# Attention scores in three products of depth 64, on two halves of TensorE's rows

## The chip, the cores and the metric

The kernel runs on one core of a Trainium2 chip. The metric is the time of one execution on the device, in microseconds (us); less is better.

## The reference

Three stages follow one another: attention with a threshold, a mixture of experts (two experts per token), and a gated dense layer. Only attention is touched. It has 4 x 8 heads, 576 positions and a head dimension of 64:

```python
scores = (q @ k.T) / sqrt(64)                      # per head, 576 x 576
thresh = max(scores, axis=-1) - tau
scores = where(scores >= thresh, scores, -1e9)
attn = exp(scores - max(scores))
attn = attn / (sum(attn) + 1e-9)
out = attn @ v                                     # per head, 576 x 64
```

The output of attention, 2304 tokens x 512, is written to a scratch tensor in memory, and the experts' stage starts from there.

## The kernel before

**Pairs and tiles.** Two heads are worked on together as a pair `g`, 16 pairs in all. The queries of a pair are cut in `TPP` = 9 tiles of 128: the even tiles `t` = 0, 2, 4, 6 are 128 queries each of head 0, the odd ones of head 1, and tile 8 (`PACK`) holds the last 64 queries of both heads. The buffers of q, k, v and of the transposed probabilities exist twice, for even and odd pairs (`par`).

**Precision.** The float32 values are split for the fast float32r products: `x_hi` is x rounded to float32r, `x_lo` the rest. `q` comes from memory twice, on partitions 0-63 and 64-127. With `low_rows` (0 on the lower 64 partitions, 1 on the upper) `q_st` gets q_hi on partitions 0-63 and q_lo on 64-127. `k` also comes twice, so `k_hi` and `k_lo` hold the same 64 rows on both halves. One product of depth 128 of `q_st` with `k_hi` is then q_hi k_hi + q_lo k_hi, and one with `k_lo` adds q_hi k_lo + q_lo k_lo. For tile 8, zeros in q make the products with head 0 and head 1 add up in one bank. The keys of head 1 are stored rotated by 64 positions, which suits the odd tiles; tile 8 undoes it by slices.

**One tile.** Scores of 128 x 576 lie in two banks of PSUM, 288 keys (`KH`) in each: `slot(t)`, three slots in rotation. Then:
- VectorE takes the negative maximum of each row (`maximum`, line 507),
- GpSimd makes the threshold from it (`threshold`, line 265) and ScalarE the exponentials (`exponent`, line 449),
- VectorE masks them with the scores and sums them up (`mask`, line 518, writes `prob`),
- TensorE transposes `prob`: four blocks of 128 keys (line 357), and after every second tile the block of the last 64 keys of both (line 353); that one goes to the second bank of the tile's own slot,
- ScalarE copies both to SBUF (`copies`, lines 466 and 458),
- TensorE multiplies with v (`values`, lines 375 to 384): one head's result on partitions 0-63 of a bank and the other's on 64-127, with v as the stationary operand of 64 columns. Each such float32 product is two instructions in the trace.

Once per pair the result is copied (lines 473 and 474), transposed (lines 392 and 397), normalized on VectorE (lines 537 and 543) and stored.

**Order on TensorE.** The loop `pair` goes over t = 0 to 8. In step t it makes the transposes of tile t-1, then the scores of tile t+2 (of the next pair, if that is 9 or more), then a portion of the product with v. In the steps 5 and 6 there is none; the transposes of the result, `out_main` and `out_tail`, stand there. The transposes wait for `prob_done`; the scores of a tile wait until the tile three before it in the same slot is masked, and, after every second tile, until its tail transpose is copied out of the slot.

**Splits.** The splits of the next pair are spread over the steps of a pair on GpSimd (`split`, lines 273 to 285, ordered by `SPLITS`). For the first pair VectorE makes them before its first maximum (lines 570 to 577). SyncE issues the loads (`load_qk`, `load_v`) two pairs ahead.

Of the kernel before, what the change touches and what calls it, by code (L numbers as in the profile page):

```python
# [14 lines left out]
P = 128  # L15
# [14 lines left out]
VB = 2 * FULL + 3  # L30
NPAIR = NH // 2
# [29 lines left out]
def as_f32(ap):  # L61
    return ap.bitcast(F32)
# [36 lines left out]
def attention(nc, ps, ident, keep, q2, k2, v2, tau, x_dram, router):  # L99
# [3 lines left out]
    with ExitStack() as ctx:  # L103
        m = Mem(nc, ctx)
        q_raw = [m.sb(f"a_q_raw{i}", [P, 2, QW]) for i in range(2)]
        k_raw = [m.sb(f"a_k_raw{i}", [P, 2, SEQ]) for i in range(2)]
        v_sb = [m.sb(f"v_sb{i}", [P, VB, HD]) for i in range(2)]
        q_st = [m.sb(f"q_st{i}", [P, 2, QW], F32R) for i in range(2)]
        k_hi = [m.sb(f"k_hi{i}", [P, 2, SEQ], F32R) for i in range(2)]
        k_lo = [m.sb(f"k_lo{i}", [P, 2, SEQ], F32R) for i in range(2)]  # L110
# [12 lines left out]
        low_rows = m.sb("low_rows", [P, 1])  # L123
# [56 lines left out]
        def _(sp):  # L180
# [37 lines left out]
            for h in range(2):  # L218
                sp.dma_start(q_raw[0][:, h, :], q2[0, :, h, :]).then_inc(first_loaded[h], 16)
                sp.dma_start(k_raw[0][:, h, :], k2[0, :, h, :]).then_inc(first_loaded[h], 16)  # L220
# [37 lines left out]
        def _(pool):  # L258
# [9 lines left out]
            def split(g, par, n):  # L268
                h, part = n // 5, n % 5
                done = 10 * (g - 1) + n  # L270
                q, k = q_raw[par][:, h, :], k_raw[par][:, h, :]
                if part == 0:
                    nc.gpsimd.tensor_scalar(q, q, tau_ok[:], HD ** -0.5, ALU.mult, ALU.mult).then_inc(prep_step, 1)
                elif part == 1:
                    wait_alone(pool, prep_step, done, passed)
                    nc.gpsimd.tensor_scalar(q_st[par][:, h, :], q, low_rows[:], 1.0, ALU.mult, ALU.mult).then_inc(prep_step, 1)
                elif part == 2:
                    wait_alone(pool, prep_step, done, passed)
                    st = q_st[par][:, h, :]
                    nc.gpsimd.tensor_tensor(st, q, as_f32(st), ALU.subtract).then_inc(prep_step, 1)  # L280
                elif part == 3:
                    nc.gpsimd.tensor_copy(k_hi[par][:, h, :], k).then_inc(prep_step, 1)
                else:
                    wait_alone(pool, prep_step, done, passed)
                    nc.gpsimd.tensor_tensor(k_lo[par][:, h, :], k, as_f32(k_hi[par][:, h, :]), ALU.subtract)\
                        .then_inc(prep_step, 1)
# [28 lines left out]
        def _(pe):  # L315
            def scores(g, par, t, first=False):
# [11 lines left out]
                for half in range(2):  # L328
                    a, b = half * KH, (half + 1) * KH
                    if t < PACK:  # L330
                        cols = slice(t // 2 * P, t // 2 * P + P)
                        for r, kT in enumerate((k_hi, k_lo)):
                            last = nc.tensor.matmul(slot(t)[:, half, :], q_st[par][:, t % 2, cols],  # L333
                                                    kT[par][:, t % 2, a:b], start=(r == 0), stop=(r == 1))
                    else:
                        cols = slice(FULL * P, QW)
                        for r, kT in enumerate((k_hi, k_lo)):
                            nc.tensor.matmul(slot(t)[:, half, :], q_st[par][:, 0, cols], kT[par][:, 0, a:b],
                                             start=(r == 0), stop=False)
                        e = min(b, FULL * P)  # L340
                        for r, kT in enumerate((k_hi, k_lo)):
                            last = nc.tensor.matmul(slot(t)[:, half, 0:e - a], q_st[par][:, 1, cols],
                                                    kT[par][:, 1, TAIL + a:TAIL + e], start=False, stop=(r == 1 and e == b))
                            if e < b:
                                last = nc.tensor.matmul(slot(t)[:, half, e - a:KH], q_st[par][:, 1, cols],
                                                        kT[par][:, 1, 0:TAIL], start=False, stop=(r == 1))
# [156 lines left out]
        def _(dve):  # L503
# [57 lines left out]
            nc.vector.memset(low_rows[0:HD], 0.0)  # L561
            nc.vector.memset(low_rows[HD:P], 1.0)
# [1064 lines left out]
```

## Time and profile before

| | us |
|---|---|
| median of 3 runs (lowest to highest) | 1197.03 (1196.41 to 1198.26) |
| the profiled execution, its time | 1196.14 |
| its span, first to last instruction | 1194.4 |
| TensorE busy, share of the span | 1156.9, 97% |
| VectorE busy | 466.5, 39% |
| ScalarE busy | 488.4, 41% |
| GpSimd busy | 458.8, 38% |
| mean granted clock of TensorE | 0.99 |

The profile is of one execution; engines are called PE (matmuls of TensorE), PEld (its weight loads), DVE (VectorE), ACT (ScalarE), POOL (GpSimd) and SP (SyncE), with a q behind the name for the queue that issues. L333 is line 333 of the kernel. Matmuls are pipelined, so a row's start tells more than its length. Attention takes roughly the first 318 us of the span.

### The profile page before, as it was taken

The numbers are of one execution on the slowest core, as the hardware profiler recorded it, in microseconds if no ns is written. First come the engines' busy times: TensorE is split into PE (matmuls) and PEld (weight loads), VectorE is DVE, ScalarE is ACT, GpSimd is POOL, SyncE is SP. The second block draws the span as 40 slices with busy tenths as digits, with TensorE's granted clock in tenths as the row PEclk, the third lists the DMA queues.
The fourth block names the chain that finished last, engine by engine and source line by source line (L and its number), as shares of the span: only waits on it lengthen the run. The fifth ranks groups of instructions, "written<-read, shape, count | busy, mean of one in ns | idle before, by whom it ended". The sixth has DMA issues, their size and how long they took to land.

```text
span 1194.4 us, 20265 instructions
## 1 busy us (share of the span) xinstructions
PE 1156.9 (97%) x6860; PEld 986.5 (83%) x6860; DVE 466.5 (39%) x1008; ACT 488.4 (41%) x940; POOL 458.8 (38%) x535
## 2 busy tenths in 40 slices
PE   6999999999899699999999999999999999999998
PEld 5677676776687598989899898989869989899997
DVE  6777777777477521212121121212033122231211
ACT  4677776766451243333333333333242122221221
POOL 4767667674120444645454555553540000000000
PEclk9999999999899799999999999999999999999999
DMA  5333433331334723333424242423230201102000
GB/s 177 110 120 111 142 112 132 122 107 59 117 89 175 275 96 116 121 124 104 140 96 139 88 139 94 133 97 122 107 114 1 79 18 61 62 17 79 9 19 27
DMA packets 58405, 120.93 MB, mean 101 GB/s; under 512 B 9984, under 2 KB 19200, under 8 KB 58368
## 3 DMA queue, kind: packets, MB, share of 16 engines
q1 hardware_dynamic: 51968, 99.73, 24.4%
q0 software_dynamic: 6400, 20.71, 5.0%
q8 instruction: 22, 0.36, 0.1%
q14 instruction: 15, 0.12, 0.0%
HBM read 99.20 MB, written 21.23 MB: 101 GB/s over the span
## 4 chain that ended last, share of the span: by engine, by line
PE 70%; DVE 1%; DMA 1%; issue 0%; ACT 0%; POOL 0%; POOLq 0%; SPq 0%; DVEq 0%
PE ps L1206 19%; PE ps L1219 18%; PE ps L1272 17%; PE ps L1288 8%; PE ps L758 2%; PE ps L738 1%; PE ps L1185 1%; PE ps L766 1%; PE ps L1247 1%; PE ps L730 1%; DMA e_x_rows<-x_scratch,e_rows 1%; PE ps L1236 0%; DMA y_scratch<-e_y_sb,e_dest 0%; DMA k_w_raw<-y_scratch 0%; DVE k_raw L826 0%
## 5 line engine op out<-in xcount | busy, mean ns | idle before, releaser
L1133 POOL TENSOR_TENSOR e_w_lo<-k_w_raw,e_w_hi 128x512 fp32r<-128x512 f32 (+1 forms) x96 | 158.1, 1662 | 69.1 <-ACT e_w_hi L1309 63.7
L1206 PE MATMUL ps<-e_xT_hi,e_w_hi 128*128 128x312 f32 x512 | 157.8, 308 | 0.2 <-issue 0.2
L1206 PE MATMUL ps<-e_xT_lo,e_w_hi 128*128 128x312 f32 x512 | 157.3, 307 | 0.0
L1206 PE MATMUL ps<-e_xT_hi,e_w_lo 128*128 128x312 f32 x512 | 157.2, 307 | 0.0
L1429 DVE SCALAR_TENSOR_TENSOR e_hT_lo<-ps,e_hT_hi 128x312 fp32r<-128x312 f32 x128 | 61.8, 483 | 196.3 <-ACT e_hT_hi L1329 196.3
L507 DVE TENSOR_REDUCE neg_max<-ps 128x1 f32<-128x576 f32 x144 | 109.0, 757 | 63.5 <-PE ps L333 59.1
L1272 PE MATMUL ps<-e_xT_hi,e_w_hi 128*128 128x384 f32 x384 | 128.4, 334 | 1.6 <-DVE e_xT_lo L1452 1.6
L1272 PE MATMUL ps<-e_xT_hi,e_w_lo 128*128 128x384 f32 x384 | 128.4, 334 | 0.0
L1272 PE MATMUL ps<-e_xT_lo,e_w_hi 128*128 128x384 f32 x384 | 128.4, 334 | 0.0
L1219 PE MATMUL ps<-e_w_hi,e_hT_hi 128*128 128x512 f32 (+1 forms) x320 | 128.0, 400 | 0.0
L1219 PE MATMUL ps<-e_w_lo,e_hT_hi 128*128 128x512 f32 (+1 forms) x320 | 125.3, 392 | 0.0
L1219 PE MATMUL ps<-e_w_hi,e_hT_lo 128*128 128x512 f32 (+1 forms) x320 | 125.3, 392 | 0.0
L518 DVE SCALAR_TENSOR_TENSOR prob<-ps,thr,expo 128x576 f32<-128x576 f32 x144 | 116.1, 806 | 1.2 <-ACT expo L449 0.6
L1329 ACT ACTIVATE e_hT_hi<-ps 128x312 fp32r<-128x312 f32 x128 | 55.2, 431 | 132.0 <-PE ps L1206 132.0
L466 ACT ACTIVATE pT<-ps 128x512 f32<-128x512 f32 x144 | 86.1, 598 | 50.6 <-PE ps L357 46.4
L449 ACT ACTIVATE expo<-ps,neg_max 128x576 f32<-128x576 f32 x144 | 105.6, 734 | 0.0
L1206 PEld LDWEIGHTS ps<-e_xT_hi,e_w_hi 128*128 128x128 f32 x512 | 97.3, 190 | 1.0 <-issue 0.6
L1206 PEld LDWEIGHTS ps<-e_xT_lo,e_w_hi 128*128 128x128 f32 x512 | 97.0, 189 | 0.3
L1206 PEld LDWEIGHTS ps<-e_xT_hi,e_w_lo 128*128 128x128 f32 x512 | 97.0, 190 | 0.0
L333 PE MATMUL ps<-k_hi,q_st 128*128 128x288 f32 x256 | 85.2, 348 | 10.1 <-DVE q_st L577 9.7
L1466 DVE TENSOR_TENSOR e_y_sb<-ps,e_y_sb 128x384 f32<-128x384 f32 x48 | 26.8, 558 | 171.2 <-PE ps L1272 168.5
L357 PE MATMUL ps<-ident,prob 128*128 128x128 f32 x576 | 90.6, 281 | 1.5 <-DVE prob L518 1.5
(213 smaller groups left out, 2227.6 us busy)
## 6 DMA issues: line engine op xcount, KB each, us to landing
k_w_raw<-in_moe_w SPq DMA_DIRECT2D x18, 2048.0 KB, 8.4
a_q_raw<-in_q SPq DMA_DIRECT2D x15, 640.0 KB, 4.2
a_k_raw<-in_k SPq DMA_DIRECT2D x15, 576.0 KB, 5.1
k_w_raw<-y_scratch SPq DMA_DIRECT2D x10, 768.0 KB, 5.4
v_sb<-in_v SPq DMA_DIRECT2D x16, 352.0 KB, 2.9
k_raw<-x_scratch SPq DMA_DIRECT2D x18, 256.0 KB, 2.8
out<-e_x_rows SPq DMA_DIRECT2D x18, 256.0 KB, 2.0
x_scratch<-e_x_rows SPq DMA_DIRECT2D x16, 256.0 KB, 2.4
```

The lines of the kernel that those rows point to most:

```text
L333: last = nc.tensor.matmul(slot(t)[:, half, :], q_st[par][:, t % 2, cols], kT[par][:, t % 2, a:b], start=(r == 0), stop=(r == 1))
L357: last = nc.tensor.transpose(main_ps[:, kt * P:(kt + 1) * P], prob[u][:, a + kt * P:a + (kt + 1) * P], ident[:])
L449: nc.scalar.activation(expo[(par + t) % 2][:].rearrange("p (a c) -> p a c", a=2), slot(t), ACT.Exp, bias=neg_max[:, s:s + 1], scale=1.0).t ...
L466: nc.scalar.activation(dst, src, ACT.Copy).then_inc(main_copied, 1)
L507: nc.vector.tensor_reduce(out=neg_max[:, s:s + 1], in_=slot(t), op=ALU.max, axis=mybir.AxisListType.XY, negate=True).then_inc(max_done, 1)
L518: nc.vector.scalar_tensor_tensor(out=prob[unit_slot(par, t)][:, a:a + SEQ].rearrange("p (a c) -> p a c", a=2), in0=slot(t), scalar=thr[:, ...
L1133: nc.gpsimd.tensor_tensor(lo[:, c, :], raw[:, c, :], as_f32(hi[:, c, :]), ALU.subtract).then_inc(lo_sem, 1)
L1206: last = nc.tensor.matmul(ps[:, 2 * (f % 2) + half, 0:HALF], w[:, c, f * P:(f + 1) * P], x[:, c, cols], start=(c == 0 and r == 0), stop=(c ...
L1219: last = nc.tensor.matmul(ps[0:rows_of(b), 4 + b % 2, :], h[:, f, b * P:b * P + rows_of(b)], w[:, f, :], start=(f == 0 and r == 0), stop=( ...
L1272: last = nc.tensor.matmul(ps[:, 2 * i + f % 2, 0:GW], w, x[:, k, :], start=(k == 0 and r == 0), stop=(k == DC - 1 and r == 2))
L1288: last = nc.tensor.matmul(ps[:, 4 + t % 2, :], g[:, f, t * P:(t + 1) * P], w, start=(f == 0 and r == 0), stop=(f == FC - 1 and r == 2))
L1429: nc.vector.scalar_tensor_tensor(out=hT_lo[:, f, cols], in0=ps[:, 2 * (f % 2) + half, 0:HALF], scalar=0.0, in1=as_f32(hT_hi[:, f, cols]), ...
```

## The change

- q is split into `q_hi` and `q_lo` in tensors of their own, each with the same 64 rows on both halves of the partitions. `low_rows` is gone.
- k lies in memory once. Its layout has three blocks (`KB`) of 288 columns: the keys of head 0, the rotated keys of head 1 (for the odd tiles), and the keys of head 1 in their own order (for tile 8). Partitions 0-63 hold the first 288 keys and partitions 64-127 the last 288.
- A tile's scores are three products, q_hi k_hi, q_hi k_lo and q_lo k_hi, each of depth 64. The first half of the keys is computed from partitions 0-63 into one bank, the second half from 64-127 into the other; the two are issued in turn. Tile 8 has these three for each head, twelve instructions in all. The product of q_lo and k_lo is left out.
- The splits keep their number and place. Those of k work on one block for head 0 and on two for head 1.

```diff
         q_raw = [m.sb(f"a_q_raw{i}", [P, 2, QW]) for i in range(2)]
-        k_raw = [m.sb(f"a_k_raw{i}", [P, 2, SEQ]) for i in range(2)]
+        k_raw = [m.sb(f"a_k_raw{i}", [P, KB, KH]) for i in range(2)]
...
-        q_st = [m.sb(f"q_st{i}", [P, 2, QW], F32R) for i in range(2)]
-        k_hi = [m.sb(f"k_hi{i}", [P, 2, SEQ], F32R) for i in range(2)]
-        k_lo = [m.sb(f"k_lo{i}", [P, 2, SEQ], F32R) for i in range(2)]
+        q_hi = [m.sb(f"q_hi{i}", [P, 2, QW], F32R) for i in range(2)]
+        q_lo = [m.sb(f"q_lo{i}", [P, 2, QW], F32R) for i in range(2)]
+        k_hi = [m.sb(f"k_hi{i}", [P, KB, KH], F32R) for i in range(2)]
+        k_lo = [m.sb(f"k_lo{i}", [P, KB, KH], F32R) for i in range(2)]
...
-        low_rows = m.sb("low_rows", [P, 1])
...
             for h in range(2):
                 sp.dma_start(q_raw[0][:, h, :], q2[0, :, h, :]).then_inc(first_loaded[h], 16)
-                sp.dma_start(k_raw[0][:, h, :], k2[0, :, h, :]).then_inc(first_loaded[h], 16)
+                kb = slice(0, 1) if h == 0 else slice(1, KB)
+                sp.dma_start(k_raw[0][:, kb, :], k2[0, :, kb, :]).then_inc(first_loaded[h], 16)
...
                 elif part == 1:
                     wait_alone(pool, prep_step, done, passed)
-                    nc.gpsimd.tensor_scalar(q_st[par][:, h, :], q, low_rows[:], 1.0, ALU.mult, ALU.mult).then_inc(prep_step, 1)
+                    nc.gpsimd.tensor_copy(q_hi[par][:, h, :], q).then_inc(prep_step, 1)
                 elif part == 2:
...
-                    nc.gpsimd.tensor_tensor(st, q, as_f32(st), ALU.subtract).then_inc(prep_step, 1)
+                    nc.gpsimd.tensor_tensor(q_lo[par][:, h, :], q, as_f32(q_hi[par][:, h, :]), ALU.subtract)\
+                        .then_inc(prep_step, 1)
                 elif part == 3:
-                    nc.gpsimd.tensor_copy(k_hi[par][:, h, :], k).then_inc(prep_step, 1)
+                    nc.gpsimd.tensor_copy(k_hi[par][:, kb, :], k_raw[par][:, kb, :]).then_inc(prep_step, 1)
                 else:
...
-                for half in range(2):
-                    a, b = half * KH, (half + 1) * KH
-                    if t < PACK:
-                        cols = slice(t // 2 * P, t // 2 * P + P)
-                        for r, kT in enumerate((k_hi, k_lo)):
-                            last = nc.tensor.matmul(slot(t)[:, half, :], q_st[par][:, t % 2, cols],
-                                                    kT[par][:, t % 2, a:b], start=(r == 0), stop=(r == 1))
-                    else:
...
+                if t < PACK:
+                    heads, cols = ((t % 2, t % 2),), slice(t // 2 * P, t // 2 * P + P)
+                else:
+                    heads, cols = ((0, 0), (1, 2)), slice(FULL * P, QW)
+                terms = [(h, kb, q, k) for h, kb in heads for q, k in ((q_hi, k_hi), (q_hi, k_lo), (q_lo, k_hi))]
+                for n, (h, kb, q, k) in enumerate(terms):
+                    for half in range(2):
+                        rows = slice(half * HD, (half + 1) * HD)
+                        last = nc.tensor.matmul(slot(t)[:, half, :], q[par][rows, h, cols], k[par][rows, kb, :],
+                                                start=(n == 0), stop=(n == len(terms) - 1))
                 last.then_inc(scores_done, 1)
...
-            nc.vector.memset(low_rows[0:HD], 0.0)
-            nc.vector.memset(low_rows[HD:P], 1.0)
...
                 nc.vector.tensor_scalar(q, q, tau_ok[:], HD ** -0.5, ALU.mult, ALU.mult).then_inc(first_step, 1)
-                nc.vector.tensor_copy(k_hi[0][:, h, :], k).then_inc(first_step, 1)
+                nc.vector.tensor_copy(k_hi[0][:, kb, :], k_raw[0][:, kb, :]).then_inc(first_step, 1)
                 dve.wait_ge(first_step, 5 * h + 1)
-                nc.vector.tensor_scalar(q_st[0][:, h, :], q, low_rows[:], None, ALU.mult).then_inc(first_step, 1)
+                nc.vector.tensor_copy(q_hi[0][:, h, :], q).then_inc(first_step, 1)
                 dve.wait_ge(first_step, 5 * h + 3)
-                nc.vector.tensor_tensor(k_lo[0][:, h, :], k, as_f32(k_hi[0][:, h, :]), ALU.subtract).then_inc(first_step, 1)
...
+                nc.vector.tensor_tensor(q_lo[0][:, h, :], q, as_f32(q_hi[0][:, h, :]), ALU.subtract).then_inc(first_step, 1)
...
-    k2 = np.empty((NPAIR, 2, HD, 2, SEQ), k.dtype)
-    k2[:, :, :, 0] = kT[:, None, :, 0]
-    k2[:, :, :, 1] = np.roll(kT[:, None, :, 1], TAIL, axis=-1)
+    k2 = np.empty((NPAIR, 2, HD, KB, KH), k.dtype)
+    for n, keys in enumerate((kT[:, :, 0], np.roll(kT[:, :, 1], TAIL, axis=-1), kT[:, :, 1])):
+        for half in range(2):
+            k2[:, half, :, n] = keys[:, :, half * KH:(half + 1) * KH]
```

## Rows read from the trace of the kernel before

**Rows 1.** Stretch, length; PE, PEld, DVE, ACT, POOL busy (instructions); clock, DMA share, GB/s.

```profile
60.80:303.30 242.50, 241.28 (x1691) 169.55 (x1690) 189.91 (x403) 170.77 (x339) 154.05 (x238) 1.00 0.34 112
```

**Rows 2.** Who waited for whom, 60 to 300 us: in total, times, longest.

```profile
DVE neg_max L507 <- PE ps L333: 47.8, 77, 1.0
...
PEld ps L353 <- DVE prob L518: 5.8, 13, 0.4
```

**Rows 3.** Line 543 from 60 to 300 us: ns min/median/max, first and last start.

```profile
L543 DVE TENSOR_SCALAR e_x_rows<-ps,rden x13: 341/343/343, 63.9 to 287.8; 128x128 f32<-128x128 f32 x13
```

**Rows 4.** Timeline, steps 1 and 2 of a pair, TensorE: start, length, group.

```profile
143.73 0.66 PE L357 MATMUL ps<-ident,prob 128*128 128x128 f32 x4
...
144.35 0.29 PE L333 MATMUL ps<-k_lo,q_st 128*128 128x288 f32 x1
...
144.62 0.29 PE L333 MATMUL ps<-k_lo,q_st 128*128 128x288 f32 x1
...
144.84 0.71 PE L375 MATMUL ps<-pT,v_sb 128*64 128x288 f32 x4
...
145.37 0.66 PE L378 MATMUL ps<-pT_tail,v_sb 128*64 128x288 f32 x4
...
145.96 0.33 PE L353 MATMUL ps<-ident,prob 128*128 128x128 f32 x1
...
146.12 0.60 PE L357 MATMUL ps<-ident,prob 128*128 128x128 f32 x4
...
146.70 0.19 PEld L333 LDWEIGHTS ps<-k_hi,q_st 128*128 128x128 f32 x1 [0.22 <-ACT pT_tail L458]
...
146.81 0.19 PEld L333 LDWEIGHTS ps<-k_lo,q_st 128*128 128x128 f32 x1
```

**Rows 5.** Timeline of TensorE, two f32 instructions of 144 columns.

```profile
360.30 0.41 PE L776 MATMUL ps<-r_both,r_rows_before 128*128 128x144 f32 x2
360.54 0.41 PE L777 MATMUL ps<-r_both,r_ones 128*128 128x144 f32 x2
```

**Rows 6.** Timeline of TensorE, first two instructions with v.

```profile
144.84 0.47 PE L375 MATMUL ps<-pT,v_sb 128*64 128x288 f32 x2
```

**Rows 7.** Timeline, steps 6 and 7 of a pair.

```profile
154.07 0.76 DVE L507 TENSOR_REDUCE neg_max<-ps 128x1 f32<-128x576 f32 x1 [0.76 <-PE ps L333]
...
154.98 0.40 PE L338 MATMUL ps<-k_hi,q_st 128*128 128x288 f32 x1
...
156.16 0.08 DVE L518 DVE_READ_ACCUMULATOR prob<-ps,thr,expo 128x1 f32 x1
...
156.24 0.33 PE L397 MATMUL ps<-ident,o_sb 128*128 128x128 f32 x1
...
156.45 0.76 DVE L507 TENSOR_REDUCE neg_max<-ps 128x1 f32<-128x576 f32 x1 [0.21 <-PE ps L345]
...
157.12 0.34 DVE L543 TENSOR_SCALAR e_x_rows<-ps,rden 128x128 f32<-128x128 f32 x1
...
157.61 0.71 PE L375 MATMUL ps<-pT,v_sb 128*64 128x288 f32 x4
```

**Rows 8.** Timeline of VectorE at the start.

```profile
5.23 0.55 DVE L570 TENSOR_SCALAR a_q_raw<-a_q_raw,tau_ok 128x640 f32<-128x640 f32 x1 [2.15 <-DMA a_k_raw<-in_k]
5.69 0.45 DVE L571 CAST k_hi<-a_k_raw 128x576 fp32r<-128x576 f32 x1
...
6.06 0.55 DVE L573 TENSOR_SCALAR q_st<-a_q_raw,low_rows 128x640 fp32r<-128x640 f32 x1
6.64 0.76 DVE L575 TENSOR_TENSOR k_lo<-a_k_raw,k_hi 128x576 fp32r<-128x576 f32 x1
7.32 0.82 DVE L577 TENSOR_TENSOR q_st<-a_q_raw,q_st 128x640 fp32r<-128x640 f32 x1
...
10.88 0.75 DVE L507 TENSOR_REDUCE neg_max<-ps 128x1 f32<-128x576 f32 x1
```

**Rows 9.** Line 285 on GpSimd, the whole span.

```profile
L285 POOL TENSOR_TENSOR k_lo<-a_k_raw,k_hi x30: 1405/1419/1436, 18.8 to 285.9; 128x576 fp32r<-128x576 f32 x30
```

More of the change, by code:

```diff
@@ L30 @@
 VB = 2 * FULL + 3
+KB = 3
 NPAIR = NH // 2
@@ L270, in split @@
                 done = 10 * (g - 1) + n
-                q, k = q_raw[par][:, h, :], k_raw[par][:, h, :]
+                q = q_raw[par][:, h, :]
+                kb = slice(0, 1) if h == 0 else slice(1, KB)
                 if part == 0:
@@ L327, in scores @@
                         pe.wait_ge(tail_copied, unit_no(g if t >= SLOTS3 else g - 1, back) + 1)
-                for half in range(2):
-                    a, b = half * KH, (half + 1) * KH
-                    if t < PACK:
-                        cols = slice(t // 2 * P, t // 2 * P + P)
-                        for r, kT in enumerate((k_hi, k_lo)):
-                            last = nc.tensor.matmul(slot(t)[:, half, :], q_st[par][:, t % 2, cols],
-                                                    kT[par][:, t % 2, a:b], start=(r == 0), stop=(r == 1))
-                    else:
[L336 to L346, printed above, removed]
+                if t < PACK:
[8 more added lines that the diff above has]
+                                                start=(n == 0), stop=(n == len(terms) - 1))
                 last.then_inc(scores_done, 1)
@@ L567, in _ @@
             for h in range(2):
-                q, k = q_raw[0][:, h, :], k_raw[0][:, h, :]
+                q = q_raw[0][:, h, :]
+                kb = slice(0, 1) if h == 0 else slice(1, KB)
                 dve.wait_ge(first_loaded[h], 32)
                 nc.vector.tensor_scalar(q, q, tau_ok[:], HD ** -0.5, ALU.mult, ALU.mult).then_inc(first_step, 1)
-                nc.vector.tensor_copy(k_hi[0][:, h, :], k).then_inc(first_step, 1)
+                nc.vector.tensor_copy(k_hi[0][:, kb, :], k_raw[0][:, kb, :]).then_inc(first_step, 1)
                 dve.wait_ge(first_step, 5 * h + 1)
-                nc.vector.tensor_scalar(q_st[0][:, h, :], q, low_rows[:], None, ALU.mult).then_inc(first_step, 1)
+                nc.vector.tensor_copy(q_hi[0][:, h, :], q).then_inc(first_step, 1)
                 dve.wait_ge(first_step, 5 * h + 3)
-                nc.vector.tensor_tensor(k_lo[0][:, h, :], k, as_f32(k_hi[0][:, h, :]), ALU.subtract).then_inc(first_step, 1)
-                st = q_st[0][:, h, :]
-                nc.vector.tensor_tensor(st, q, as_f32(st), ALU.subtract).then_inc(first_step, 1)
+                nc.vector.tensor_tensor(k_lo[0][:, kb, :], k_raw[0][:, kb, :], as_f32(k_hi[0][:, kb, :]), ALU.subtract)\
+                    .then_inc(first_step, 1)
+                nc.vector.tensor_tensor(q_lo[0][:, h, :], q, as_f32(q_hi[0][:, h, :]), ALU.subtract).then_inc(first_step, 1)
             maximum(0, 0)
@@ L1601, in lay_out @@
     out["q"] = q2.reshape(NPAIR, P, 2, QW)
-    out["k"] = k2.reshape(NPAIR, P, 2, SEQ)
+    out["k"] = k2.reshape(NPAIR, P, KB, KH)
     out["v"] = v2
```

5 lines of the change are left out of this document (2 added, 3 removed).

## The prediction

> **What bounds the kernel.** The change lies in attention alone, so after the page I read the engines' busy time in that stretch by itself: TensorE is busy for 241.28 of 242.5 us at a granted clock of 1.00, VectorE for 189.91, ScalarE for 170.77, GpSimd for 154.05, and the DMA engines for a share of 0.34 [rows 1]. Busy time counts overlapping matmuls as busy to the end, so it doesn't say who waits for whom; the waits do: VectorE stands 47.8 us before its maxima until the scores are there, while TensorE waits for the masked tile (prob) only 5.8 us in 13 cases [rows 2]. So TensorE sets the pace. The normalization of the tail (line 543) comes once per pair of heads: 13 of them from 63.9 to 287.8 us, so a pair takes 223.9/12 = 18.66 us [rows 3]. Of the 16 pairs some 14.5 run in this pattern (the first is not yet warm and has no products with v until its step 7; the last has none of the next pair's scores).
>
> Then the timeline of TensorE, step by step. In step t of a pair it makes the transposes of tile t-1 (T), the scores of tile t+2 (S) and a portion of prob x v (V). Call a step closed if T has a tail transpose (t = 0, 2, 4, 6, 8). The open step at 143.73 and the closed one at 145.96 show [rows 4]:
> - A scores product of 288 columns follows the one before it by (144.62-144.35)/2 = 0.133 us. Four are 0.53 us.
> - Two weight loads of 128 columns in sequence start 0.11 us apart (146.70 and 146.81).
> - V uses 64 columns of the array for each head. Going from S to V costs 144.84-144.62 = 0.22 us instead of 0.133, and from V to T 0.34 us after the last V product (it starts at about 145.62) instead of 0.24. So a change of the tiling costs about 0.09 us of standing still; and the next load isn't hidden any more.
> - In the open step S follows T at once: last T at 143.73+0.66-0.27 = 144.12, second S at 144.35, which is 0.108 + 0.133. In the closed one the last T is at 146.12+0.60-0.27 = 146.45, and the first load of S comes only at 146.70, after pT_tail. This is TensorE's other wait: scores may not overwrite a bank before ScalarE has copied the tail transpose (pT_tail) out of it. It is 0.25 us from the last T here; I count 0.20 to 0.25 us for a closed step.
>
> **Do two tiles of the array work at once?** The gain hangs on this, and nothing in this trace is tiled by rows. But V is tiled by columns. One f32 instruction takes two cycles per column: two of 144 columns take 360.54-360.30 = 0.24 us [rows 5], that is 0.12 us or 288 cycles of 2.4 GHz each. One of 288 columns alone would be 0.24 us, four 0.96 us. The four V instructions take 145.37-144.84 = 0.53 us [rows 4]. Thus the two heads run side by side. The first two are 0.47 us long together [rows 6], hardly more than one alone (0.41 us), so they start within some ns; the four are 0.71 us long, so the last two start 0.71-0.41 = 0.30 us after the first two: 0.24 us of product and 0.05 us for a load of 64 columns. Had the two heads' loads gone one after the other, it would be 0.35 us. So loads overlap too. I take this over to tiles by rows: one round (both halves of the keys) costs 0.133 us, as one product of 288 columns does now. The bounds of a round are 0.122 us (the pace of V, 0.24 us for 576 cycles, scaled to 288) and 0.267 us (nothing overlaps); I take 0.133, the row of the same data type and width.
>
> **The change in S.** An ordinary tile goes from 4 products to 3 rounds: -0.133+0.007 (start of the second half's product, as in V) = -0.126 us. The tail tile goes from ten products, 154.98 to 156.24 = 1.26 us [rows 7], to six rounds, 0.80 us.
>
> **What is added: two tilings more.** T uses 128x128, S now 64x128, V 128x64. Before, T to S was no change. Now it is: 0.09 us of stillness and a load of 0.107 us that isn't hidden, 0.197 us. S to V and V to T were paid already. In the steps 5 and 6 output transposes follow S instead of V, so there S to T is new as well: 0.09 us and about 0.055 us (second transpose 0.165 us after the first in [rows 4], at 145.96 and 146.12, instead of 0.109). The trace shows such a stop only for the columns; I take the same for rows, bounds nothing and twice as much.
>
> The Trainium skill, TensorEngine Tiling (Array Packing), Key Properties, says that a change of tiling mode drains TensorE, and that tiles load and multiply independently. The first speaks against the change, the second for it; the trace agrees with both for column tiles (0.09 us; 0.53 us for four). Without the first the sum below would be that of the rival "no stop", with it that of the forecast.
>
> Per step, from the start of one T to the next:
> - 1 and 3 (open, V after): +0.197-0.126 = +0.07 each.
> - 2, 4, 8, 0 (closed, V after): in 0.20 to 0.25 us the wait for pT_tail already holds the 0.197 us, so nothing is added: -0.126 each, -0.50. If that cover were gone, it would be +0.07 each.
> - 5 (open, then output transposes): +0.197-0.126+0.145 = +0.21.
> - 6 (closed, tail tile): six rounds and the stop to out_tail: first load 0.107, five rounds 0.665, skew 0.007, last round and stop 0.133+0.09, in all 1.00 us against 1.26, -0.27 rounded (the first load was unhidden before too). Here VectorE comes near: the maximum at 154.07, now 0.06 later, starts a chain without idle time through the mask that ends at 156.16+0.08, and T of step 7 follows at once [rows 7]. So of the net -0.06 of steps 5 and 6 about -0.05 gets through. The maximum of the tail tile waits for S until 156.45; now VectorE is free at 156.30 and S ready as early, -0.14, and so is the normalization at 157.12.
> - 7 (open): V at 157.61 waits for this normalization. S itself is at +0.07, V can begin about 0.11 earlier in all.
> Sum of the pair: step 5 to 7 about -0.11, 8 and 0 -0.25, 1 and 3 +0.14, 2 and 4 -0.25: -0.47 us. Without the effects of VectorE it would be -0.35. I take -0.46, times 14.5: -6.7 us.
>
> **The start.** Here the first loads and VectorE's splits are the path: 5.23 is the wait for k, and the maximum at 10.88 comes behind both heads' splits [rows 8]. k of the first head is 288 wide instead of 576: its cast from 0.37 to 0.19 us (5.69 to 6.06), its k_lo from 0.68 to 0.34 us (6.64 to 7.32). q_hi is a plain copy: 0.58 us (6.06 to 6.64) becomes 0.37*640/576 = 0.41 us, twice. That is -0.18-0.34-0.34, about -0.8 us. k is also 144 KB less of the 608 KB for which VectorE waited 2.15 us until 5.23 [rows 8]; bounds 0 and 2.15*144/608 = 0.51 us, I take 0.3. Both memsets lie beside the load of tau: nothing. Together -1.1 us. In the rest of the first pair T, S and T alternate without V, under VectorE's pace; -0.3 us, bounds -1 and +1.
>
> **At nothing.** The splits of the later pairs on GpSimd: the q steps stay as wide as they are, k of the first head is halved (k_lo from 1.42 to 0.71 us), and GpSimd is idle a third of the time [rows 1, 9]; the next pair's scores need them only in step 7. If this cover were gone, 1 us per pair would be at stake, in favour. The loads of k (576 KB to 432 KB) are hidden behind a pair of 18.66 us. All that follows attention is moved, not changed. Waits aren't added; what queues behind S on TensorE is V, as before.
>
> **Sum.** -6.7-1.1-0.3 = -8.1 us. The profiled execution took 1196.14 us (span 1194.4 us), the median of the runs is 1197.03 us. 1197.0-8.1 = 1188.9, forecast 1189 us. Its own range, with a round of 0.125 to 0.14 us and a stop of 0.06 to 0.13 us (some 13 such places in a pair, four of them partly covered), is 1183 to 1197.
>
> **Rivals.**
> - *No stop between 128 and 64 rows.* Then all steps have -0.126 and step 6 -0.46, -1.45 us per pair, of which VectorE (14.6 of 18.6 us busy, but dense in the steps 6 to 8) lets perhaps 1.3 through: -19-1.4, 1177 us. For it: nothing stops when only the operands change, as T to S now. Against it: each change seen in columns stops. 16%.
> - *The row tiles don't run at once.* Six products of 0.133 us, +0.27 per ordinary tile, +0.34 for the tail tile: +2.5 per pair, with the stops +3.4: 1197+49-1 = 1245 us, 1232 us without stops. For it: no row of this trace shows tiles by rows, and both halves write the same partitions, other than V. Against it: V. 12%.
> - *Products overlap, weight loads don't.* A round then is two loads, 0.215 us: 30 rounds per pair times 0.08 = +2.5, less 0.46: +2.0 per pair, 1225 us. Against it is the 0.30 us in V. 6%.
> - *Half-hearted overlap.* The break-even is a round of 0.133+8.1/(14.5*30) = 0.152 us. In the middle between 0.133 and the 0.215 us of the rival before it is 0.174 us: +0.041*30-0.46 = +0.77 per pair, 1197+11-1 = 1207 us. 6%.
>   The Trainium skill, TensorE: Matmul & The Clock Gate, Measured speedup vs the span model, gives 3.07 times for four tiles of 32 rows; by that ratio a round would be 0.133*4/3.07 = 0.173 us, an estimate that would make it 1207 us too. No run here shows it.
>
> The forecast has 60%. "Faster by over 0.2%" (about what a measurement of this kernel can tell from no change) is below 1194.6 us: 0.83 of the forecast's 60% and all of "no stop" make 0.66. Within 0.2%: 0.12. Slower: the three others and a little of the first: 0.22. For 8 in 10 the range takes in "no stop" and an edge of the half-hearted case: 1171 to 1204 us.
>
> **What the profile after would show.** Scores of both halves within some ns of each other, rounds 0.13 us apart; the first load of S 0.20 us after the last T in open steps and unchanged in closed ones; 1.0 us instead of 1.26 us for the tail tile with its stop; a pair in 18.2 us; the first maximum at 9.8 us. Wrong would be: rounds above 0.15 us, a stop above 0.15 us, or a granted clock below 1.00 in attention.

## The result and the profile after

| | before | after |
|---|---|---|
| median of 4 runs each (lowest to highest), us | 1197.07 (1196.41 to 1198.26) | 1189.59 (1189.04 to 1191.21) |
| the profiled execution, its time, us | 1196.14 | 1189.32 |
| its span, us | 1194.4 | 1187.6 |
| TensorE busy, us | 1156.9 | 1150.2 |
| GpSimd busy, us | 458.8 | 445.0 |

The changed kernel takes 0.9942 of the time, 95% interval 0.9929 to 0.9956. 1189.0 was forecast; the time is 7.5 us less where 8.1 were summed up.

The engines' busy time in attention (stretch, length; PE, PEld, DVE, ACT, POOL with their instructions; clock, DMA share, GB/s), beside [rows 1]:

```profile
60.00:303.00 243.00, 242.20 (x1971) 155.68 (x1968) 194.57 (x415) 177.27 (x347) 142.78 (x240) 1.00 0.33 106
```

The waits in the same stretch, and the normalization of the tail, which comes once per pair:

```profile
DVE neg_max L501 <- PE ps L339: 47.2, 79, 1.0
```

```profile
L537 DVE TENSOR_SCALAR e_x_rows<-ps,rden x13: 341/342/343, 63.2 to 281.8; 128x128 f32<-128x128 f32 x13
```

TensorE still sets the pace: VectorE waits 47.2 us for scores, against 47.8 [rows 2]. The normalization gives (281.8-63.2)/12 = 18.22 us per pair, against 18.66 [rows 3]. Lines have moved: scores are L339, transposes L351, tail transposes L347, products with v L369 to L378, output transposes L386 and L391.

The timeline of TensorE in an open step and the closed one behind it (start, length, group), beside [rows 4]:

```profile
141.04 0.66 PE L351 MATMUL ps<-ident,prob 128*128 128x128 f32 x4
141.62 0.40 PE L339 MATMUL ps<-k_hi,q_hi 64*128 64x288 f32 x2
141.86 0.29 PE L339 MATMUL ps<-k_lo,q_hi 64*128 64x288 f32 x2
141.99 0.29 PE L339 MATMUL ps<-k_hi,q_lo 64*128 64x288 f32 x2
142.21 0.71 PE L369 MATMUL ps<-pT,v_sb 128*64 128x288 f32 x4
...
143.34 0.33 PE L347 MATMUL ps<-ident,prob 128*128 128x128 f32 x1
...
144.08 0.19 PEld L339 LDWEIGHTS ps<-k_hi,q_hi 64*128 64x128 f32 x2 [0.22 <-ACT pT_tail L452]
```

Each row of scores holds two instructions: both halves start within 0.01 us of each other. The second pair of them comes 0.24 us behind the first, the third 0.13 us behind the second (141.99-141.86). In the open step the second pair stands 141.86-141.04 = 0.82 us behind the first transpose; before the change the second product stood 144.35-143.73 = 0.62 us behind it [rows 4]. These 0.20 us are the new stop with the load that is then not hidden. In the closed step the same 0.2 us already belonged to the wait for the copy of the tail (pT_tail).

VectorE and the tail tile on TensorE in the steps 6 and 7, beside [rows 7]:

```profile
151.31 0.76 DVE L501 TENSOR_REDUCE neg_max<-ps 128x1 f32<-128x576 f32 x1 [0.81 <-PE ps L339]
...
152.33 0.40 PE L339 MATMUL ps<-k_hi,q_hi 64*128 64x288 f32 x2
...
153.32 0.33 PE L391 MATMUL ps<-ident,o_sb 128*128 128x128 f32 x1
153.41 0.08 DVE L512 DVE_READ_ACCUMULATOR prob<-ps,thr,expo 128x1 f32 x1
153.43 0.76 DVE L501 TENSOR_REDUCE neg_max<-ps 128x1 f32<-128x576 f32 x1
```

The tail tile's scores last 153.32-152.33 = 0.99 us with their stop. VectorE goes from the mask into the next maximum without idle time, as before the change it did not [rows 7].

From the starts of the transposes, medians over the pairs, us:

| step | 0 | 1 | 2 | 3 | 4 | 5 | 6 | 7 | 8 | pair |
|---|---|---|---|---|---|---|---|---|---|---|
| before | 2.06 | 2.23 | 2.11 | 2.23 | 2.54 | 1.47 | 2.10 | 1.85 | 2.06 | 18.63 |
| after | 1.92 | 2.30 | 1.97 | 2.30 | 2.42 | 1.67 | 1.86 | 1.82 | 1.92 | 18.18 |

VectorE at the start, beside [rows 8]:

```profile
4.89 0.55 DVE L563 TENSOR_SCALAR a_q_raw<-a_q_raw,tau_ok 128x640 f32<-128x640 f32 x1 [1.84 <-DMA a_k_raw<-in_k]
5.36 0.30 DVE L564 CAST k_hi<-a_k_raw 128x288 fp32r<-128x288 f32 x1
5.58 0.49 DVE L566 CAST q_hi<-a_q_raw 128x640 fp32r<-128x640 f32 x1
6.10 0.46 DVE L568 TENSOR_TENSOR k_lo<-a_k_raw,k_hi 128x288 fp32r<-128x288 f32 x1
6.47 0.82 DVE L570 TENSOR_TENSOR q_lo<-a_q_raw,q_hi 128x640 fp32r<-128x640 f32 x1
8.21 0.55 DVE L563 TENSOR_SCALAR a_q_raw<-a_q_raw,tau_ok 128x640 f32<-128x640 f32 x1 [0.92 <-DMA a_k_raw<-in_k]
...
10.98 0.75 DVE L501 TENSOR_REDUCE neg_max<-ps 128x1 f32<-128x576 f32 x1
```

The wait for head 0's k ends 0.34 us earlier and its splits end at 7.29 instead of 8.14. But then VectorE waits 0.92 us for head 1's loads, and the first maximum starts at 10.98, 0.10 us later than before [rows 8]. The trace before also has the landing of the first pair's two loads of k (two lines on L220, which issues them):

```profile
L220 SPq DMA_DIRECT2D a_k_raw<-in_k x2: 424/434/443, 1.7 to 2.6; - x2
DMA to landing us min/median/max: 3.4/4.3/5.2
```

The one issued at 2.6 us, for head 1, landed 5.2 us later, at 7.8: only 0.2 us ahead of VectorE, which came to it at 8.05. The landing scatters from run to run: in the eight executions below and here whose start is this code (after, 1, 2, 4, 5, 8, 9, 11), head 1's splits begin at 8.21, 8.50, 7.14, 7.71, 8.53, 8.19, 8.43 and 8.71 us, all but that at 7.14 with a wait for k. With the start of before (before, 3, 10) they begin at 8.05, 8.19 and 8.34, the last two with waits of 0.14 and 0.35 us.

Attention ends 6.4 us earlier: the first transposes of the next stage stand at 313.5 instead of 319.9. A little comes behind it, where TensorE runs at its lower level (granted clock 0.50, 1.2 of 2.4 GHz). This is the row of that stretch, before and after the change:

```profile
317.60:324.40 6.80, 4.46 (x21) 4.26 (x22) 1.34 (x4) 2.94 (x6) 3.16 (x13) 0.50 0.40 121
```

```profile
313.80:317.20 3.40, 3.40 (x18) 3.17 (x16) 0.82 (x3) 2.84 (x6) 2.81 (x13) 0.50 0.44 131
```

6.8 us became 3.4 us, and that stage's second kind of product (L738, now L731) stands 6.7 us earlier instead of 6.4. The work in this place is the same code, and no step of the prediction had it. It doesn't belong to the change: the kernel before with only another order (experiment 10) has the short stretch too,

```profile
321.20:324.50 3.30, 3.19 (x16) 2.84 (x14) 1.47 (x3) 2.76 (x6) 2.71 (x11) 0.50 0.51 159
```

and in all thirteen profiled executions here it is 3.4 us long in seven (after, 1, 3, 6, 7, 8, 10) and 6.8 us in six (before, 2, 4, 5, 9, 11), with either tiling. What decides between the two is open.

### The profile page after: what moved, and what is told of

The parts are those of the page before. It is cut to its first block, busy times and chain, and to the rows that moved or that the text cites. A ratio compares the mean times of both kernels' runs of the same rounds, so it can differ in the third digit from the quotient of the medians.

```text
span 1187.6 us, 20839 instructions
## 1 busy us (share of the span) xinstructions
PE 1150.2 (97%) x7148; PEld 963.0 (81%) x7148; DVE 465.2 (39%) x1006; ACT 490.7 (41%) x940; POOL 445.0 (37%) x535
## 4 chain that ended last, share of the span: by engine, by line
PE 70%; DVE 1%; DMA 1%; issue 0%; POOL 0%; ACT 0%; POOLq 0%; SPq 0%; DVEq 0%
PE ps L1199 19%; PE ps L1212 19%; PE ps L1265 17%; PE ps L1281 8%; PE ps L751 2%; PE ps L731 1%; PE ps L1178 1%; PE ps L759 1%; PE ps L1240 1%; PE ps L723 1%; DMA e_x_rows<-x_scratch,e_rows 1%; PE ps L1229 0%; POOL e_x_rows L713 0%; DMA y_scratch<-e_y_sb,e_dest 0%; DMA k_w_raw<-y_scratch 0%
## 5 line engine op out<-in xcount | busy, mean ns | idle before, releaser
L351 PE MATMUL ps<-ident,prob 128*128 128x128 f32 x576 | 91.2, 282 | 1.8 <-DVE prob L512 1.8
L1335 ACT ACTIVATE e_y_sb<-ps 128x512 f32<-128x512 f32 (+1 forms) x40 | 23.9, 598 | 164.3 <-PE ps L1212 164.3
```

The costliest lines, as they stand in the source:

```text
L351: last = nc.tensor.transpose(main_ps[:, kt * P:(kt + 1) * P], prob[u][:, a + kt * P:a + (kt + 1) * P], ident[:])
```

## Experiments

Ratios are to the kernel before, measured beside each. A pair's length is taken from the normalization of the tail as above, unless steps are told.

**1. One term more: what a round costs.**

```diff
-((q_hi, k_hi), (q_hi, k_lo), (q_lo, k_hi))
+((q_hi, k_hi), (q_hi, k_lo), (q_lo, k_hi), (q_lo, k_lo))
```

> The changed kernel with a fourth term, q_lo k_lo, so a round more for an ordinary tile and two more for tile 8. If rounds of the two row tiles cost 0.133 us and lie on TensorE's path, a pair takes 10 x 0.133 = 1.33 us more (19.5 us instead of 18.18), times 14.5 = +19 us: 1209 us. If the gain of the change came from the shorter splits and loads of k and the products were covered: at most 1192 us, the pair at 18.2 us.

1209.36 us, 1.0103 (1.0086 to 1.0120); a pair takes 19.44 us. Ten rounds more cost 1.22 us, 0.122 each, nearly all of the 0.133 us between two rounds. A round here is one term for both halves of the keys. Rounds lie on the path, and the gain of 7.5 us hangs on the term that was dropped: with all four, the new arrangement is 12 us slower than the kernel before.

**2. All products of one half ahead of the other's.**

```diff
-                for n, (h, kb, q, k) in enumerate(terms):
-                    for half in range(2):
+                for half in range(2):
+                    for n, (h, kb, q, k) in enumerate(terms):
```

> The changed kernel with the same instructions in another order: all products of the first half of the keys, then all of the second. If the array takes instructions in order and a product waits for the one before it on its own rows, only the last of the first half and the first of the second lie side by side: 5 x 0.133 us instead of 3 for an ordinary tile, 11 instead of 6 for tile 8, +2.8 us per pair, 1230 us. If each row tile takes its own instructions out of the queue as it comes free: no change, 1190 us.

1195.09 us, 0.9984 (0.9974 to 0.9993); a pair takes 18.53 us. Neither expectation held. The timeline, an ordinary tile and then the tail tile:

```profile
142.89 0.41 PE L339 MATMUL ps<-k_hi,q_hi 64*128 64x288 f32 x2
143.12 0.30 PE L339 MATMUL ps<-k_lo,q_hi 64*128 64x288 f32 x2
143.25 0.30 PE L339 MATMUL ps<-k_hi,q_lo 64*128 64x288 f32 x2
...
153.62 0.40 PE L339 MATMUL ps<-k_hi,q_hi 64*128 64x288 f32 x1
153.87 0.29 PE L339 MATMUL ps<-k_lo,q_hi 64*128 64x288 f32 x1
153.99 0.29 PE L339 MATMUL ps<-k_hi,q_lo 64*128 64x288 f32 x1
154.00 0.42 PE L339 MATMUL ps<-k_hi,q_hi 64*128 64x288 f32 x2
```

With three products of the first half ahead of the second's in the queue, the halves still start together (x2 within a row). With six ahead, in the tail tile, the second half starts 0.38 us late; step 6 takes 2.17 us instead of 1.86, and 0.31*14.5 = 4.5 us of the 5.5 lost is that. Of the nine tiles of a pair, issuing in turn is needed only for the tail tile.

**3. The kernel before with three products in place of four.** It leaves out q*k_lo for the second half of the keys, and in the tail tile k_lo of head 1; the tiling stays that of before.

```diff
-                        for r, kT in enumerate((k_hi, k_lo)):
+                        for r, kT in enumerate((k_hi, k_lo)[:2 - half]):
...
-                        for r, kT in enumerate((k_hi, k_lo)):
+                        for kT in (k_hi,):
```

> The kernel before, still 128 rows deep, with the array time of the changed one but none of its new tiling changes: q_st with k_lo is left out for the second half of the keys in the ordinary tiles, and for the keys of head 1 in tile 8. If entering and leaving the row tiling costs what was worked out (0.2 us in four open steps, 0.145 us in two), this is the case without stops: 17.2 to 17.4 us per pair, 1177 us. If those stops cost nothing and three rounds are simply worth that little: the same as the changed kernel, 1190 us.

1179.25 us, 0.9851 (0.9835 to 0.9868), a pair in 17.56 us. Step 5, an open one, on the timeline:

```profile
144.76 0.66 PE L357 MATMUL ps<-ident,prob 128*128 128x128 f32 x4
145.18 0.38 PE L333 MATMUL ps<-k_hi,q_st 128*128 128x288 f32 x1
...
145.52 0.30 PE L333 MATMUL ps<-k_hi,q_st 128*128 128x288 f32 x1
145.66 0.60 PE L392 MATMUL ps<-ident,o_sb 128*128 128x128 f32 x4
```

The last scores product starts 0.76 us behind the first transpose instead of 0.95 (141.99-141.04 in the changed kernel), and output transposes follow it in 0.14 us instead of 0.22. By the medians of the steps, 1 and 3 take 2.10 us instead of 2.30, step 5 takes 1.32 instead of 1.67; the closed steps 0, 2, 4 and 8 are the same within 0.01 us. So this is the same time for scores without the change of rows: the new stops cost 0.20, 0.20 and 0.35 us, and in the steps 6 and 7, where VectorE comes near, the net is 0.05 us the other way. In all it is 18.18-17.50 = 0.68 us per pair by the medians. The whole kernel is 10.3 us shorter than the changed one, 0.7 us of it in the first pair (15.63 us instead of 16.35).

**4. The products with v in four steps instead of seven,** so that fewer changes of tiling are left.

```diff
-            OWN = {7: ((0, 0),), 8: ((0, 1),)}
-            LATE = {0: ((0, 2),), 1: ((0, 3), (0, 4)), 2: ((1, 0),), 3: ((1, 1), (1, 2)), 4: ((1, 3), (1, 4))}
+            OWN = {8: ((0, 0), (0, 1))}
+            LATE = {1: ((0, 2), (0, 3), (0, 4)), 3: ((1, 0), (1, 1), (1, 2)), 4: ((1, 3), (1, 4))}
```

> The changed kernel with the portions of prob x v gathered in four steps of a pair (8, 1, 3, 4) instead of seven. If each change of tiling stops TensorE, three steps lose S to V (0.144 us) and V to T (0.145) and get S to T (0.145): -0.43 us per pair, 1183 us. If the stops don't count and the gathering only starves VectorE: 1190 us or more, with longer waits of its maxima.

1197.0 us, 0.9998 (0.9989 to 1.0008), a pair in 18.68 us: missed. The timeline around a step without v:

```profile
143.83 0.60 ACT L460 ACTIVATE pT<-ps 128x512 f32<-128x512 f32 x1 [0.16 <-PE ps L351]
...
144.57 0.63 PE L351 MATMUL ps<-ident,prob 128*128 128x128 f32 x4 [0.19 <-ACT pT L460]
```

The next transposes need the bank that ScalarE is copying out of until 144.43, so the steps 0 and 2, now without v, take 1.54 us. Without this wait it would be about 1.3: 1.92 us, less 0.46 for the portion of v (what step 1 grows by), less 0.15 for the saved change. In the changed kernel v fills that time.

**5. Both halves on the same 64 rows.** The second half of the scores is computed from the first half's keys.

```diff
-                        rows = slice(half * HD, (half + 1) * HD)
+                        rows = slice(0, HD)
```

> The changed kernel with both halves of the keys computed from partitions 0-63, so every product meets the one before it on its own rows (the second half gets the keys of the first, so the scores of that half are others, and the experts' stage may get another number of units; only the attention stretch is read). If the gain of three rounds is the two row tiles working at once: six products of 0.133 us in a row, +0.40 us for an ordinary tile and +0.80 for tile 8, +4.0 us, 22.2 us per pair. If the array has the same pace without tiles (a product of depth 64 being half as long): 18.2 us.

A single execution took 1324.62 us; its total isn't compared, since other scores lead to other work for the experts. A pair takes 22.02 us.

```profile
141.55 0.53 PE L339 MATMUL ps<-k_hi,q_hi 64*128 64x288 f32 x2
141.92 0.42 PE L339 MATMUL ps<-k_lo,q_hi 64*128 64x288 f32 x2
142.19 0.42 PE L339 MATMUL ps<-k_hi,q_lo 64*128 64x288 f32 x2
```

Two products now take 0.27 us instead of 0.13. That they run at once comes from the two sets of rows, and it is worth 3.8 us per pair.

**6. The start: k splits of the first pair on GpSimd,** the third block of k loaded and split last, the first maximum ahead of head 1's splits.

```diff
+                sp.dma_start(k_raw[0][:, h, :], k2[0, :, h, :]).then_inc(first_loaded[h], 16)
+            sp.dma_start(k_raw[0][:, 2, :], k2[0, :, 2, :]).then_inc(third_loaded, 16)
...
+                nc.gpsimd.tensor_copy(k_hi[0][:, n, :], k_raw[0][:, n, :]).then_inc(first_k, 1)
...
+                if h == 0:
+                    maximum(0, 0)
```

> The changed kernel with another start: the first pair's splits of k are made by GpSimd beside VectorE's splits of q, the third block of k (for tile 8) is loaded and split last, and VectorE takes the first maximum between the two heads. If the start is bound by the loads of head 1 and then by VectorE's chain behind them, the first maximum is done by about 8.5 us instead of 11.7, the first mask by about 11 instead of 14.7: 1.5 to 3 us less, 1187 to 1188 us. If the clock of TensorE at half level rules the first 20 us: within 0.5 us of 1189.6.

1189.6 us, 0.9938 (0.9925 to 0.9952). The start of VectorE and GpSimd:

```profile
4.76 0.77 POOL L315 CAST k_hi<-a_k_raw 128x288 fp32r<-128x288 f32 x1 [2.89 <-DMA a_k_raw<-in_k]
...
5.92 1.29 DVE L581 TENSOR_TENSOR q_lo<-a_q_raw,q_hi 128x640 fp32r<-128x640 f32 x1
...
8.44 0.76 DVE L516 TENSOR_REDUCE neg_max<-ps 128x1 f32<-128x576 f32 x1 [1.23 <-PE ps L354]
...
9.11 1.04 DVE L577 TENSOR_SCALAR a_q_raw<-a_q_raw,tau_ok 128x640 f32<-128x640 f32 x1
...
13.40 0.81 DVE L527 SCALAR_TENSOR_TENSOR prob<-ps,thr,expo 128x576 f32<-128x576 f32 x1
```

The first maximum is 2.5 us earlier, the first mask only 0.5 (13.40 against 13.88). Two things take the gain back. VectorE waits 1.23 us for the scores of head 0 and takes their maximum before it turns to head 1, so head 1 starts only at 9.11. And beside GpSimd's splits q_lo takes 1.29 us instead of 0.82 and the scaling of q 1.04 instead of 0.55.

**7. Only the third block of k later,** split by GpSimd; the rest of the start as in the changed kernel.

```diff
+                sp.dma_start(k_raw[0][:, h, :], k2[0, :, h, :]).then_inc(first_loaded[h], 16)
+            sp.dma_start(k_raw[0][:, 2, :], k2[0, :, 2, :]).then_inc(third_loaded, 16)
...
+            nc.gpsimd.tensor_copy(k_hi[0][:, 2, :], k_raw[0][:, 2, :]).then_inc(first_k, 1)
...
-                kb = slice(0, 1) if h == 0 else slice(1, KB)
+                kb = slice(h, h + 1)
```

> The changed kernel; only the third block of k of the first pair is loaded after everything else of this pair and split by GpSimd. If VectorE's wait until 8.21 us is for the bytes of head 1's loads, 144 of 1072 KB less bring it to about 7.8, and two half-wide splits save 0.5 us more: the first maximum at about 10.1 instead of 10.98 us, 1188.7 us. If that wait has another reason (the issue of the loads one by one), it stays at 8.2 and the maximum comes at 10.5 us.

1189.31 us, 0.9933 (0.9919 to 0.9946). VectorE's second head, and GpSimd beside it:

```profile
7.38 0.76 DVE L573 TENSOR_SCALAR a_q_raw<-a_q_raw,tau_ok 128x640 f32<-128x640 f32 x1
7.98 0.81 POOL L313 TENSOR_TENSOR k_lo<-a_k_raw,k_hi 128x288 fp32r<-128x288 f32 x1 [0.18 <-POOL k_hi L311]
8.06 0.90 DVE L574 CAST k_hi<-a_k_raw 128x288 fp32r<-128x288 f32 x1
...
10.51 0.75 DVE L511 TENSOR_REDUCE neg_max<-ps 128x1 f32<-128x576 f32 x1
```

Head 1, with 144 KB less to wait for, starts at 7.38 without a wait, but its splits stretch beside GpSimd's, so that the first maximum comes at 10.51 instead of the 10.1 put down. And this is one execution; with the changed kernel's own start such values go from 7.14 to 8.71, so it doesn't show that the 144 KB did it. Experiment 2, which leaves the start alone, happened to have its loads in time; its VectorE:

```profile
7.14 0.55 DVE L563 TENSOR_SCALAR a_q_raw<-a_q_raw,tau_ok 128x640 f32<-128x640 f32 x1
...
9.91 0.75 DVE L501 TENSOR_REDUCE neg_max<-ps 128x1 f32<-128x576 f32 x1
```

Where head 1's loads are early, the first maximum is at 9.91, about the 9.8 that was forecast; so in the other seven, where VectorE waits for them, it is these loads that hold the start. By their times neither 6 nor 7 can be told from the changed kernel.

**8. GpSimd's k splits of head 0 twice as wide,** as they were.

```diff
-                kb = slice(0, 1) if h == 0 else slice(1, KB)
+                kb = slice(0, 2) if h == 0 else slice(1, KB)
```

> The changed kernel with GpSimd's splits of k for head 0 as wide as before (576 columns; the second block is split twice with the same result), 1 us more of GpSimd per pair. If the shorter splits are worth nothing, as predicted: 1189.6 us, 18.18 us per pair. If GpSimd's time is part of the gain: up to 1 us per pair, 1204 us.

1189.76 us, 0.9931 (0.9916 to 0.9946), a pair in 18.23 us: the smaller splits are worth nothing, as put down.

**9 to 11. A turned order.** In odd steps scores come ahead of the transposes, so that the scores of two tiles follow each other and there are fewer changes of tiling; v moves to the steps 1, 3, 7 and 8, and the output transposes with it.

```diff
+            OWN = {7: ((0, 0), (0, 1)), 8: ((0, 2), (0, 3), (0, 4))}
+            LATE = {1: ((1, 0), (1, 1)), 3: ((1, 2), (1, 3), (1, 4))}
...
-                    if t > 0:
+                    if t and t % 2 == 0:
                         transposes(g, par, t - 1)
...
+                    if t % 2:
+                        transposes(g, par, t - 1)
```

> The changed kernel with the order turned in every second step, so that parts with the same tiling meet: in odd steps scores come before the transposes (S S instead of S T S), the portions of v stand in four steps (1, 3, 7, 8) between transposes, ScalarE's exponentials come before its copies in odd steps. Stops per pair now: 9 T to S (0.2), 7 S to V (0.144), 7 V to T (0.155), 2 S to T (0.145), 4.2 us; then 5 T to S, 4 S to T, 4 into V, 4 out of V, 2.8 us: -1.4 us of TensorE, a pair in 16.8 us if nothing else binds. VectorE's work is about 16.4 us per pair, so 16.9 to 17.3 us and 1171 to 1177 us. If the stops are not the point, or the copies of the one transpose bank become the wait as in the run with v in four steps: 18.2 us or more, 1190 us.

1189.54 us, 0.9933 (0.9915 to 0.9952), a pair in 17.99 us: missed. The six executions took 1185.92 to 1192.67 us, and the profiled one, with 1192.06, is among the longest. The timeline in step 6:

```profile
154.44 0.66 PE L351 MATMUL ps<-ident,prob 128*128 128x128 f32 x4 [0.34 <-ACT pT L462]
```

The four transposes of tile 5 wait for ScalarE's copy of tile 4, which stands behind an exp. And the first pair takes 20.1 us instead of 16.4:

```profile
26.97 1.12 PE L351 MATMUL ps<-ident,prob 128*128 128x128 f32 x4 [0.39 <-ACT pT L462]
...
30.48 0.66 PE L351 MATMUL ps<-ident,prob 128*128 128x128 f32 x4
```

Four transposes still take 1.12 us at 26.97 and 0.66 us only from 30.48; in the changed kernel they take 0.6 us from 20.95. The column of the granted clock reads 1.00 in both stretches, so that TensorE ran at the lower of its levels until then is read from this pace alone.

The same order on the kernel before:

> The kernel before (128 rows deep) with the same turned order. It has no stop between T and S, so only the three steps that lose their portion of v count: three times S to V and V to T, -0.9 us per pair, 17.7 us, 1184 us. If the order helped by something else than stops (waits for pT_tail, the slack of VectorE), it would gain as much as the changed kernel does, 17.3 us.

1197.19 us, 1.0004 (0.9995 to 1.0012), a pair in 18.61 us: no gain, so neither expectation held, and three steps without v were not worth the 0.9 us put down. Between the tiles of before the order saves no change of rows; where it does, it saves 0.2 us per pair. Then the changed kernel with two mends: the first pair in the old order, and the copies ahead of the exp in step 5.

```diff
-                    if t and t % 2 == 0:
+                    turn = before and t % 2 == 1
+                    if t and not turn:
...
+                    turn = before and t in (1, 3, 7)
```

> The changed kernel in the turned order (odd steps issue their scores ahead of their transposes), but with the first pair of heads in the old order, and with ScalarE's copies of probabilities ahead of the exp in step 5. In the turned order before this, TensorE's transposes of tile 5 waited 0.45 us for the copies of tile 4, and the first pair lasted 20.08 us in place of 16.35. If these two places hold the time, a pair lasts 17.98 - 0.45 = 17.5 us, the first pair 16.3 again, and the kernel gains about (18.18 - 17.5) x 14 = 9.5 us on the changed kernel: about 1180 us. Rival: VectorE, which in the turned order waits up to 1.5 us for scores, has become the bound; then a pair stays at 17.9 or more, only the first pair comes back, and the kernel takes 1186 us or more.

1185.39 us, 0.9892 (0.9872 to 0.9912): the fastest that computes everything, 4.2 us under the changed kernel. The first pair takes 16.35 us again, but a pair still takes (296.5-63.3)/13 = 17.94 us, about what the rival had. The wait for the copies is gone, and two others stand in its place:

```profile
150.76 0.19 PEld L339 LDWEIGHTS ps<-k_hi,q_hi 64*128 64x128 f32 x2 [0.35 <-ACT pT_tail L455]
...
151.88 0.19 PEld L339 LDWEIGHTS ps<-k_hi,q_hi 64*128 64x128 f32 x2 [0.29 <-DVE prob L518]
```

Tile 5's tail copy stands behind an exp on ScalarE, and the scores after the tail tile's wait for VectorE's mask of the tile three before in their slot. With the scores of two tiles back to back, VectorE waits up to 1.5 us for scores in one place and is late in the next. That this bounds the turned order is argued from these rows; no run takes the waits away.

## Why the prediction came out as it did

**The pairs: as forecast, but for a few hundredths.** From the first maximum of the second pair to the end of attention 6.5 us are gained (first maxima of the last pair: 288.79 before, 282.76 after; attention's end 319.94 and 313.50), where -6.7 was the term. The table of steps has +0.07 in 1 and 3, -0.12 to -0.14 in 0, 2, 4 and 8, +0.20 in 5 and -0.24 in 6 (forecast +0.07, -0.126, +0.21 and -0.27). The steps 5 to 7 together gain 0.07 us instead of 0.11. The terms behind them:
- The round of 0.133 us, both row tiles at once: in the rows after, and priced by adding one (1) and by taking the second set of rows away (5).
- The stop for a change of rows, taken over from columns at 0.197 us: 0.20 us in steps 1 and 3, and 0.35 in step 5, where 0.197 and 0.145 had been summed up (3). The trace before showed none, and this was the term that decided between 1189 and 1177 us.
- The Trainium skill, TensorEngine Tiling (Array Packing), Key Properties, has both rules: a change of mode drains TensorE, tiles run independently. The 0.20 us of experiment 3 agree with the first, the rounds of 0.133 us with the second.
- The wait for the tail's copy covered the stop in the closed steps: they are 0.13 us shorter, as long as without any stop (3).
- The tail tile in 0.99 us (1.00), step 7 shorter by 0.03 us. VectorE went from the mask straight into the maximum, which was written ahead too.
- GpSimd at nothing: borne out by 8. The loads at nothing: no run changes them alone, but between 60 and 300 us no engine waits for a load, before or after.

**The start: wrong.** -1.1 us had been summed up, +0.10 us was measured at the first maximum. The step that failed is that VectorE's splits of both heads are the path and head 0's savings go through. They came: -0.85 us at the end of head 0's splits, of which -0.34 from the shorter load (q_hi took 0.52 us instead of the 0.41 reckoned). But q and k of head 1 are as large as before (320 and 288 KB), and I hadn't asked when they land. In the trace before, head 1 stood at 8.05 behind head 0's splits without idle time [rows 8]; that bounds the landing from above only, and the sum took it as 7.1 or earlier. The same trace has the landing, 7.8, and by it at most 0.2 us could be won there. In the executions after it lies at 8.3 in the middle, so the gain waits there; the one with an early landing (2) had 0.97 us of the 1.1. Why the loads aren't sooner with 144 KB less ahead of them is open. In 6 and 7, where the third block of k is issued by itself, all three loads behind head 0's have landed at 7.2 us; two executions don't show whether that is more than the scatter. Experiment 6, which takes k's splits off VectorE, wins 2.5 us at the first maximum and keeps 0.5 of it at the first mask.

**The first pair: too large.** -0.05 us instead of -0.3 (first maxima 16.35 us apart, before 16.40). Its transposes and scores alternate without v, so each tile's scores bring a stop that nothing covers; without the change of rows the same pair takes 15.63 us (3).

**The sum.** 0.10-0.05-6.49 = -6.44 us to the end of attention, and 0.4 us behind it that was nobody's term, make the 6.8 us by which the span is shorter. The medians stand 7.5 us apart, of which 0.7 is the scatter of single executions: the profiled ones lie 0.9 us under the median before and 0.3 under it after. So the nearness of 1189.6 to 1189.0 is in part luck: the scatter and the 0.4 us stand where 1.2 us of the start were missing, and by spans the sum was 1.3 us too large.

**The rivals.** "No stop" falls by the 0.20 us and by 3; "tiles not at once", "weight loads don't overlap" and "half-hearted overlap" fall by rounds of 0.133 us and by 5, and with the last the estimate of 0.173 us for a round. Overlap cannot be taken for granted, though: without the second set of rows (5) the same products cost 3.8 us more per pair, which would be the slower outcome. The chances don't quite add up: the three slower rivals have 24% together, while "slower" was given 0.22 with a little of the forecast in it.

## What to carry to other kernels

Cost a new tiling by its changes as well as by its products. Here three products instead of four bring 18 us (3), and the stops at the changes take 10 of them back, although in the closed steps a wait that stands there anyway covers them. When a load and the work behind it both get shorter, look for the next load in line: its end may be hidden behind that work today, and the trace has it as the time to landing. An order that saves changes must be checked on the engines behind TensorE; here it moved the waits to them (4, 9 and 11).

## What the hardware showed beside

- **TensorE takes products for a free set of rows from behind in its queue.** With three products of the other half (and their loads) ahead the halves start within 0.01 us; with six, 0.38 us apart (2). The Trainium skill, TensorE: Matmul & The Clock Gate, The mechanism, lets weight loads be pulled ahead, but has matmuls start in program order. By that the second half would begin no earlier than the first half's third product, 0.36 us behind its first; the row of 142.89 in 2 differs, and the measurement decides.
- **GpSimd and VectorE slow each other when both work on SBUF** (6, 7): a subtraction of 640 columns on VectorE takes 1.29 us instead of 0.82, a cast of 288 columns 0.90 where one of 576 takes 0.45, a cast on GpSimd 0.77 instead of 0.42. The Trainium skill, SBUF — State Buffer, SBUF: two separate sides, calls the ports they share a lock held for a whole instruction. The rows of 7 agree with it: the cast at 8.06 ends at 8.96, 0.17 us behind GpSimd's subtraction (7.98 to 8.79).
- **The first stretch at TensorE's slow pace isn't of fixed length**: it ends at about 20 us in the changed kernel and at about 30 us in 9, where transposes wait for copies in every second step. The waits aren't the only thing that lengthens it: in 5, which has the changed kernel's order, products stand 0.24 us apart (instead of 0.13) until 61 us. What decides it is open.
